# The last group's output turned by TensorE and stored in two transfers

## The chip, the cores and the metric

One core of a Trainium2 chip (trn2) runs the kernel. The metric is the device time of one execution in microseconds; the time of a kernel is the median of its runs.

## The reference

The kernel computes three stages on 8192 tokens of width 192. `x` is [2, 4096, 192]. The input and output of every stage are f32.

```python
w = softmax(weight_gen)                    # [2, 4096, 8 heads, 7 taps], over the taps
out = einsum('bshk,bskhg->bshg', w, x_unf) # x_unf: each token's last 7 tokens, 24 columns a head
x = out.reshape(8192, 192)
h = x @ moe_w_in;   x = (max(h, 0) ** 2) @ moe_w_out        # 192 -> 2048 -> 192
h = x @ moe2_w_in;  x = (h * sigmoid(1.702 * h)) @ moe2_w_out  # 192 -> 2048 -> 192
```

The result is [8192, 192].

## The kernel before

**Tiles.** Token `64 * p + s` lives on partition `p` (128 partitions, 64 tokens each). A group is 4 consecutive tokens of every partition, 512 tokens in all; there are 16 groups. For the matmuls a group's activations are turned so that the 192 features lie on partitions and the 512 tokens are columns. 192 features are 128 "main" rows and 64 "rest" rows.

**Arithmetic.** Each matmul operand is split into a high and a low part in `fp32r`, and products are summed from high times high, low times high and high times low. A "pair" step covers two 128-wide chunks of the 2048 hidden features: `hidden_product` or the first half of `both_products` (L765 to L808) fills the PSUM tile `hidden`, ScalarE (L497 to L513) and VectorE (L618 to L620) make `g_hi` and `g_lo` from it, and two steps later the output product adds them into `acc`. One `acc` per layer has two PSUM banks: bank 0 is the main part (features 0 to 127 by 512 tokens), bank 1 the rest part. In bank 1 rows 0 to 63 and rows 64 to 127 hold two halves of the sum for the same 64 features, which have to be added.

**Order of the work.** The order is written out by hand: `opening`, a loop of 14 `a_round`, and `closing` (L76 to L91), as lists of steps that every engine walks through in its own way. Engines meet at semaphores. `closing` ends with six pairs of the last group in the second layer and the step "out" of that group; TensorE's last two output products (`output_product`, L739 to L753) run with no hidden product beside them.

**The output.** The step "out" waits for the last output product of its group (`g_used`). VectorE turns the main bank by 32 x 32 blocks into `work` (L637); ScalarE copies the upper half of the rest bank (L542); VectorE adds the halves (L639) and turns the sum (L642). A 32 x 32 turn puts 32 features of 4 tokens beside each other, so `store` (L344) writes blocks of 32 partitions, each with runs of 32 f32 (128 bytes): 24 transfers of 16 KB for a group. For the groups before the last all 24 are issued on SP's queue while TensorE works on the next group. For the last group SP issues 12 and ScalarE's queue 12; of each, 8 wait for the main turn (L637) and 4 for the turn of the rest (L642). SP then waits until everything has landed.

**Names.** `first` is the SBUF buffer of the first layer's ReLU (used until the first layer's last pair), `ident` the f32 identity matrix that GpSimd builds at the start, `minus` its negative, and `attn` the attention result, which TensorE turns for the first two groups through `ident` (L876, `x_product`).

Of the kernel before, what the change touches and what calls it, by code (L numbers as in the profile page):

```python
# [8 lines left out]
ALU = mybir.AluOpType  # L9
ACT = mybir.ActivationFunctionType  # L10
AX = mybir.AxisListType

P = 128
# [32 lines left out]
def other(what, g, x=GELU, acc=GELU, after=None):  # L46
    return Step(what, g, None, None, None, None, x, acc, after)
# [30 lines left out]
def closing(i):  # L78


    n = FIRST_N + 16 * i
    steps = [pair(i + 1, n + p, p % 2, p + 4, RELU2) for p in range(4)]
    steps += [pair(i, n + 4 + p, p % 2, p, GELU) for p in range(3)]
    steps += [other("fold", i + 1, x=RELU2, acc=RELU2, after=n + 3)]
    steps += [other("split", i + 1, x=RELU2, acc=RELU2, after=n + 3)]
    steps += [pair(i, n + 7 + p, (p + 1) % 2, p + 3, GELU) for p in range(5)]
    steps += [pair(i + 1, n + 12 + p, p % 2, p, GELU, x=RELU2, acc=RELU2) for p in range(2)]
    steps += [other("out", i, after=n + 11)]
    steps += [pair(i + 1, n + 14 + p, p % 2, p + 2, GELU, x=RELU2, acc=RELU2) for p in range(6)]
    steps += [other("out", i + 1, acc=RELU2, after=n + 19)]  # L90
    return steps  # L91


def build(nc, x, weight_gen, w_ins, w_outs, out):
# [18 lines left out]
    with ExitStack() as ctx:  # L113
        def sb(name, shape, dt=F32):
            return ctx.enter_context(nc.sbuf_tensor(name, shape, dt))
# [4 lines left out]
        def sem(name):  # L120
            return ctx.enter_context(nc.semaphore(name))
# [23 lines left out]
        ident = sb("ident", [P, P])  # L145
        minus = sb("minus", [P, P], F32R)
        table = sb("table", [P, 1])
        turnstile = sb("turnstile", [P, 1])
        sums_of = sb("sums_of", [P, TG * H])

        upper = raw[0:HALF, 0, :]
        rest = raw[0:HALF, 1, :]
# [51 lines left out]
        out_turned = sem("out_turned")  # L204
        out_ready = sem("out_ready")
        table_in = sem("table_in")

# [163 lines left out]
        @block.sync  # L373
        def _(sp):
            sp.sem_inc(out_done, STORES)


            sp.dma_start(probs[:, 0:TG * LOGITS], wg_dram[:, 0:TG * LOGITS]).then_inc(logits_in[0], 16)
            for p0, p1 in HALOS[:2]:
                load_halo(sp, p0, p1)  # L380

            def load_piece(q):
                kind, layer, part = pieces[q]
                if kind == "out":
                    src = w_outs[layer].rearrange("(c p) d -> p c d", p=P)[:, 4 * part:4 * part + 4, :]
                    sp.dma_start(piece_raw(q), src).then_inc(piece_in[q % 4], 16)
                    return
                cols = slice(1024 * part, 1024 * part + 1024)
                if kind == "in":
                    sp.dma_start(piece_raw(q), w_ins[layer][0:P, cols]).then_inc(piece_in[q % 4], 16)  # L390
                    return
                for r in range(2):
                    sp.dma_start(piece_raw(q)[HALF * r:HALF * r + HALF, :],
                                 w_ins[layer][P:D, cols]).then_inc(piece_in[q % 4], 16)

            sp.wait_ge(halo_in, 16 * 5)
            for q in range(2):
                load_piece(q)
            sp.dma_start(probs[:, TG * LOGITS:2 * TG * LOGITS],
                         wg_dram[:, TG * LOGITS:2 * TG * LOGITS]).then_inc(logits_in[1], 16)  # L400
            for q in range(2, 4):
                load_piece(q)
            sp.dma_start(window[:, PAD + TG:, :].rearrange("p t d -> p (t d)"),
                         x_dram[:, TG * D:2 * TG * D]).then_inc(window_in, 16)
            sp.dma_start(probs[:, 2 * TG * LOGITS:], wg_dram[:, 2 * TG * LOGITS:]).then_inc(logits_in[2], 16)
            for q in range(4, 16):
                piece_split(sp, q - 4)
                load_piece(q)

            def load_window(at):  # L410
                sp.dma_start(window[:, 0:TG + PAD, :].rearrange("p t d -> p (t d)"),
                             x_dram[:, at]).then_inc(window_in, 16)

            def shuffle(g):

                sp.wait_ge(x_turned, g - 1)
                for q in range(4):
                    for a in range(6):
                        row = QUAD * a if a < 4 else QUAD * (a - 2)
                        src = turned[QUAD * q:QUAD * q + QUAD, P * a:P * a + P]  # L420
                        sp.dma_start(raw[row:row + QUAD, a // 4, P * q:P * q + P], src).then_inc(raw_in, 16)  # L421

            FIRST = (2 * TG - PAD) * D
            sp.wait_ge(attn_ready, 2)
            load_window(slice(FIRST, FIRST + (TG + PAD) * D))
            with sp.Fori(0, ROUNDS - 1) as i:
                shuffle(i + 2)
                load_window(bass.ds(i * (TG * D) + FIRST + TG * D, (TG + PAD) * D))
                sp.wait_ge(out_ready, i + 2)
                store(sp, i, (3, 2, 1, 0))  # L430
            shuffle(GROUPS - 1)
            for g in range(ROUNDS - 1, GROUPS - 1):
                sp.wait_ge(out_ready, g + 2)
                store(sp, g, (3, 2, 1, 0))
            sp.wait_ge(out_turned, GROUPS)
            store(sp, GROUPS - 1, (3, 2), (0, 1, 2, 3))
            sp.wait_ge(out_ready, GROUPS + 1)
            store(sp, GROUPS - 1, (3, 2), (4, 5))
            sp.wait_ge(out_done, STORES * (GROUPS + 1))

        @block.gpsimd
        def _(pool):
            nc.gpsimd.memset(window[0:1, 0:PAD, :], 0.0).then_inc(zeroed, 1)
            nc.gpsimd.memset(window[HALF:HALF + 1, 0:PAD, :], 0.0).then_inc(zeroed, 1)
            pool.wait_ge(zeroed, 2)
            nc.gpsimd.memset(ident[:], 0.0).then_inc(consts, 1)
            pool.wait_ge(consts, 1)
            nc.gpsimd.affine_select(out=ident[:], in_=ident[:], compare_op=ALU.not_equal, fill=1.0,
                                    base=0, pattern=[[-1, P]], channel_multiplier=1).then_inc(consts, 1)
            pool.wait_ge(consts, 2)  # L450
            nc.gpsimd.tensor_scalar_mul(minus[:], ident[:], -1.0).then_inc(consts, 1)

            def lo_piece(q):
                pool.wait_ge(piece_hi, q + 1)
                before = sum(lo_ops(r) for r in BY_POOL if r < q)
                split_piece_lo(nc.gpsimd, q, piece_lo_pool, before)
                if pieces[q][0] == "rest":
                    pool.wait_ge(piece_lo_pool, before + 2)

            for q in BY_POOL:  # L460
                lo_piece(q)
# [12 lines left out]
        def x_arrived(eng, s):  # L474
            if isinstance(s.g, int):
                eng.wait_ge(x_product_done, s.g + 1)
            else:
                eng.wait_ge(raw_in, (s.g - 1) * SHUFFLES)

        def by_half(plane):  # L480
            return plane.rearrange("p (b n) -> p b n", b=2)
# [2 lines left out]
        def _(act):  # L484
# [30 lines left out]
            def do(s, opened=False):  # L515
# [23 lines left out]
                elif s.what == "out":  # L539
                    act.wait_ge(g_used, s.after + 1)  # L540
                    act.wait_ge(out_summed, s.g + 1)
                    nc.scalar.activation(out_upper, acc[s.acc][HALF:P, 1, :], ACT.Copy).then_inc(out_copied, 1)  # L542

            act.sem_inc(out_summed, 1)
            act.sem_inc(out_ready, 1)
# [28 lines left out]
                        act.wait_ge(table_in, i + 1)  # L574
            for s in closing(ROUNDS):
                do(s)
            act.wait_ge(out_turned, GROUPS)
            store(act, GROUPS - 1, (1, 0), (0, 1, 2, 3))
            act.wait_ge(out_ready, GROUPS + 1)
            store(act, GROUPS - 1, (1, 0), (4, 5))  # L580

        @block.vector
        def _(dve):
# [39 lines left out]
            def do(s, opened=False):  # L623
# [10 lines left out]
                elif s.what == "out":  # L634
# [5 lines left out]
                                            ALU.add).then_inc(out_summed, 1)  # L640
                    dve.wait_ge(out_summed, s.g + 2)
                    nc.vector.transpose(out_tokens[0:HALF, N:], out_rest).then_inc(out_ready, 1)  # L642
                elif s.what == "fold":
                    dve.wait_ge(upper_copied, s.g + 1)
                    if not opened:
# [64 lines left out]
        def _(pe):  # L710
# [29 lines left out]
            def output_product(s):  # L740


                for c in range(2):
# [3 lines left out]
                    main, rest2 = acc[s.acc][:, 0, :], acc[s.acc][:, 1, :]  # L747
                    nc.tensor.matmul(main, w[:, 0:P], hi, start=begin, stop=False)
                    nc.tensor.matmul(main, w[:, 0:P], lo, start=False, stop=False)
                    nc.tensor.matmul(main, w[:, 2 * P:], hi, start=False, stop=end)  # L750
                    nc.tensor.matmul(rest2, w[:, P:2 * P], hi, start=begin, stop=False)
                    last = nc.tensor.matmul(rest2, w[:, P:2 * P], lo, start=False, stop=end)
                last.then_inc(g_used, 1)  # L753

            def output_free(s, opened):
# [162 lines left out]
                output_product(s)  # L918


# [1 line left out]
_INS = ["x", "weight_gen", "moe_w_in", "moe_w_out", "moe2_w_in", "moe2_w_out"]  # L922

# [18 lines left out]
```

## Time and profile before

| | us |
|---|---|
| median of 3 runs | 1142.45 |
| lowest and highest | 1141.87 and 1142.80 |
| the profiled execution, its own time | 1141.39 |
| its span, from first to last instruction | 1139.6 |

TensorE is busy for 98% of the span, VectorE 64%, ScalarE 59%, GpSimd 1%. The table is read like this: the profiled execution is one run of its own, 1.06 us below the median, and its span leaves out 1.79 us around the first and the last instruction. Sums made on the profile's clock are made against the span.

### The profile page before, as it was taken

The numbers are of one execution on the slowest core, as the hardware profiler recorded it, in microseconds if no ns is written. First come the engines' busy times: TensorE is split into PE (matmuls) and PEld (weight loads), VectorE is DVE, ScalarE is ACT, GpSimd is POOL, SyncE is SP. The second block draws the span as 40 slices with busy tenths as digits, with TensorE's granted clock in tenths as the row PEclk, the third lists the DMA queues.
The fourth block names the chain that finished last, engine by engine and source line by source line (L and its number), as shares of the span: only waits on it lengthen the run. The fifth ranks groups of instructions, "written<-read, shape, count | busy, mean of one in ns | idle before, by whom it ended". The sixth has DMA issues, their size and how long they took to land.

```text
span 1139.6 us, 25321 instructions
## 1 busy us (share of the span) xinstructions
PE 1118.2 (98%) x9750; PEld 921.7 (81%) x9750; DVE 725.6 (64%) x874; ACT 668.4 (59%) x711; POOL 9.1 (1%) x13
## 2 busy tenths in 40 slices
PE   5999999999999999999999999999999999999997
PEld 3898888888888888888888888888888888888885
DVE  6887584765847568485675847658485685845432
ACT  4975655556556565665556565565655656555553
POOL 1020000000000000000000000000000000000000
PEclk9999999999999999999999999999999999999999
DMA  7220101001010010101001010010101001000001
GB/s 241 75 91 7 44 14 48 14 10 44 8 48 14 20 40 7 44 14 48 14 8 43 11 48 14 12 44 7 47 14 45 17 6 43 14 14 15 1 7 22
DMA packets 79809, 36.44 MB, mean 32 GB/s; under 512 B 61358, under 2 KB 76462, under 8 KB 79660
## 3 DMA queue, kind: packets, MB, share of 16 engines
q1 hardware_dynamic: 77822, 35.27, 11.7%
q10 hardware_dynamic: 1966, 0.88, 0.3%
q8 instruction: 15, 0.25, 0.1%
q14 instruction: 6, 0.05, 0.0%
HBM read 24.30 MB, written 6.29 MB: 27 GB/s over the span
## 4 chain that ended last, share of the span: by engine, by line
PE 92%; DVE 3%; ACT 1%; SPq 1%; DMA 1%; issue 1%; ACTq 0%; DVEq 0%
PE hidden L787 38%; PE acc L798 19%; PE acc L806 19%; PE acc L802 10%; PE hidden L791 5%; SPq L421 1%; DVE attn L341 1%; DVE g_lo L620 1%; PE hidden L864 1%; DMA window<-x 0%; DVE term L313 0%; DMA work<-moe_w_in 0%; ACT first L497 0%; ACT gate L506 0%; ACT g_hi L502 0%
## 5 line engine op out<-in xcount | busy, mean ns | idle before, releaser
L787 PE MATMUL hidden<-xin,win 64*128 64x512 f32 x4064 | 658.0, 386 | 0.0
L798 PE MATMUL acc<-g_hi,wout 64*128 64x512 f32 x2032 | 542.5, 386 | 0.6 <-DVE g_lo L620 0.6
L787 PEld LDWEIGHTS hidden<-xin,win 64*128 64x128 f32 x4064 | 474.5, 184 | 77.9
L620 DVE TENSOR_TENSOR g_lo<-gate,g_hi 128x1024 fp32r<-128x1024 f32 x256 | 314.5, 1229 | 233.7 <-ACT g_hi L513 227.7
L798 PEld LDWEIGHTS acc<-g_hi,wout 64*128 64x128 f32 x2032 | 373.4, 184 | 40.7 <-DVE g_lo L620 2.1
L806 PE MATMUL acc<-g_lo,wout 64*128 64x512 f32 x1016 | 311.7, 386 | 0.0
L802 PE MATMUL acc<-g_lo,wout 64*128 64x512 f32 x1016 | 311.3, 386 | 0.0
L806 PE MATMUL acc<-g_hi,wout 64*128 64x512 f32 x1016 | 311.2, 386 | 0.0
L497 ACT ACTIVATE first<-hidden 128x1024 f32<-128x1024 f32 x128 | 131.5, 1027 | 201.2 <-PE hidden L787 199.0
L509 ACT ACTIVATE gate<-hidden 128x1024 f32<-128x1024 f32 x128 | 131.2, 1025 | 194.4 <-PE hidden L787 191.9
L806 PEld LDWEIGHTS acc<-g_hi,wout 64*128 64x128 f32 x1016 | 186.9, 184 | 19.6
L802 PEld LDWEIGHTS acc<-g_lo,wout 64*128 64x128 f32 x1016 | 186.9, 184 | 19.6
L806 PEld LDWEIGHTS acc<-g_lo,wout 64*128 64x128 f32 x1016 | 186.7, 184 | 19.5
L618 DVE CAST g_hi<-gate 128x1024 fp32r<-128x1024 f32 x122 | 84.5, 692 | 124.4 <-ACT gate L506 124.4
L506 ACT ACTIVATE gate<-first 128x1024 f32<-128x1024 f32 x128 | 135.9, 1062 | 6.1
L513 ACT ACTIVATE g_hi<-gate 128x1024 fp32r<-128x1024 f32 x128 | 135.9, 1062 | 4.1
L791 PE MATMUL hidden<-xin,tail 64*128 64x512 f32 x508 | 99.5, 386 | 0.0
L313 DVE TENSOR_TENSOR term<-window,probs 128x768 f32<-128x768 f32 x96 | 91.5, 954 | 4.3
L341 DVE TENSOR_TENSOR attn<-attn,term 128x768 f32<-128x768 f32 x96 | 91.3, 951 | 0.0
L791 PEld LDWEIGHTS hidden<-xin,tail 64*128 64x128 f32 x508 | 48.2, 184 | 9.7
L521 ACT ACTIVATE xin<-raw 128x512 fp32r<-128x512 f32 x14 | 8.9, 632 | 35.1 <-DMA raw<-term 35.1
L629 DVE TENSOR_TENSOR xin<-raw,xin 128x512 fp32r<-128x512 f32 x14 | 9.7, 692 | 26.8 <-ACT xin L521 26.8
(80 smaller groups left out, 351.0 us busy)
## 6 DMA issues: line engine op xcount, KB each, us to landing
window<-x SPq DMA_DIRECT2D x14, 960.0 KB, 4.8
out<-work SPq DMA_DIRECT2D x372, 16.0 KB, 1.4
raw<-term SPq DMA_DIRECT2D x336, 16.0 KB, 1.8
work<-moe_w_out SPq DMA_DIRECT2D x8, 384.0 KB, 4.2
work<-moe_w_in SPq DMA_DIRECT2D x4, 512.0 KB, 4.0
work<-moe_w_in SPq DMA_DIRECT2D x8, 256.0 KB, 4.4
probs<-weight_gen SPq DMA_DIRECT2D x1, 1568.0 KB, 11.7
window<-x ACTq DMA_DIRECT2D x1, 384.0 KB, 3.6
```

Source lines behind the costliest of these rows:

```text
L313: return eng.tensor_tensor(dst.rearrange("p t (h g) -> p t h g", h=H), xs, w.to_broadcast([P, t1 - t0, H, G]), ALU.mult)
L341: last = nc.vector.tensor_tensor(total, total, term[:, k % 2, :, :], ALU.add)
L497: nc.scalar.activation(first[:, s.k, :], hidden_of(s), ACT.Relu).then_inc(hidden_taken, 1)
L506: nc.scalar.activation(gate[:, s.k, :], first[:, s.k, :], ACT.Square).then_inc(squared, 1)
L509: nc.scalar.activation(gate[:, s.k, :], hidden_of(s), ACT.Gelu_apprx_sigmoid).then_inc(hidden_taken, 1)
L513: nc.scalar.activation(g_hi[:, s.k, :], gate[:, s.k, :], ACT.Copy).then_inc(hi_done[GELU], 1)
L620: nc.vector.tensor_tensor(g_lo[:, s.k, :], gate[:, s.k, :], g_hi[:, s.k, :], ALU.subtract).then_inc(g_ready, 1)
L787: return nc.tensor.matmul(hidden[:, s.k, chunk, :], w[rows, wi, odd if chunk else even], xt[rows, xi, :], start=start, stop=stop)
L791: return nc.tensor.matmul(hidden[:, s.k, chunk, :], last_lo[rows, s.j, :], xt[rows, xi, :], start=False, stop=False)
L798: return nc.tensor.matmul(acc[b.acc][:, 0, :], wo[rows, 2 * b.j + c, wcols], g_hi[rows, b.k, c * N:(c + 1) * N], start=start, stop=False)
L802: return nc.tensor.matmul(acc[b.acc][:, 0, :], wo[rows, 2 * b.j + c, 0:P], g_lo[rows, b.k, c * N:(c + 1) * N], start=False, stop=stop)
L806: return nc.tensor.matmul(acc[b.acc][:, 1, :], wo[rows, 2 * b.j + c, P:2 * P], g[rows, b.k, c * N:(c + 1) * N], start=start, stop=stop)
```

## The change

Only the last group's output is changed; the groups before it are stored as they were.

- GpSimd builds one more constant, `fold_eye` = `ident[:, 0:64]` + `ident[:, 64:128]`, a 128 x 64 matrix that picks a row and the row 64 below it.
- The last group's step is now "last". TensorE signals `main_done` at the last matmul of the main bank, which is the third from the end of its output products. ScalarE copies the main bank into `first`, VectorE the rest bank; both copies reorder the columns from (block of 32, token, 32) to (token, 128).
- TensorE then makes, for each of the 4 tokens, a transpose of the main part (128 columns, through `ident`) and a matmul of the rest part with `fold_eye` (64 columns), which turns it and adds the two halves. They land in `hidden` as 128 partitions by 192 features a token.
- ScalarE copies tokens 0 and 1 out of PSUM and stores them in one transfer; VectorE copies tokens 2 and 3 and SP stores them. Each transfer has 128 rows of 1536 bytes.

```diff
@@ closing
-    steps += [other("out", i + 1, acc=RELU2, after=n + 19)]
+    steps += [other("last", i + 1, acc=RELU2, after=n + 19)]
@@ build
+        fold_eye = sb("fold_eye", [P, HALF])
+        last_main = first[:, 0, 0:N]
+        last_rest = first[:, 0, N:2 * N]
+        last_tokens = first[:, 1, 0:TG * D].rearrange("p (t d) -> p t d", d=D)
+        last_dram = out.rearrange("(p g t) d -> g p t d", p=P, t=TG)[T // TG - 1]
@@ SP
-            sp.wait_ge(out_turned, GROUPS)
-            store(sp, GROUPS - 1, (3, 2), (0, 1, 2, 3))
-            sp.wait_ge(out_ready, GROUPS + 1)
-            store(sp, GROUPS - 1, (3, 2), (4, 5))
-            sp.wait_ge(out_done, STORES * (GROUPS + 1))
+            sp.wait_ge(upper_out, 1)
+            sp.dma_start(last_dram[:, 2:4, :], last_tokens[:, 2:4, :]).then_inc(out_done, 16)
+            sp.wait_ge(out_done, STORES * GROUPS + 32)
@@ GpSimd
+            pool.wait_ge(consts, 3)
+            nc.gpsimd.tensor_tensor(fold_eye[:], ident[:, 0:HALF], ident[:, HALF:P], ALU.add).then_inc(consts, 1)
@@ helpers
+        def by_column(plane):
+            return plane.rearrange("p (q t n) -> p t q n", t=TG, n=QUAD)
+        def by_token(plane):
+            return plane.rearrange("p (t q n) -> p t q n", t=TG, n=QUAD)
@@ ScalarE
+                elif s.what == "last":
+                    act.wait_ge(main_done, 1)
+                    nc.scalar.activation(by_token(last_main), by_column(acc[s.acc][:, 0, :]),
+                                         ACT.Copy).then_inc(main_copied, 1)
+                    act.wait_ge(tokens_summed, 1)
+                    nc.scalar.activation(last_tokens[:, 0:2, :], hidden[:, 0, :, 0:D], ACT.Copy).then_inc(lower_out, 1)
...
-            act.wait_ge(out_turned, GROUPS)
-            store(act, GROUPS - 1, (1, 0), (0, 1, 2, 3))
-            act.wait_ge(out_ready, GROUPS + 1)
-            store(act, GROUPS - 1, (1, 0), (4, 5))
+            act.wait_ge(lower_out, 1)
+            act.dma_start(last_dram[:, 0:2, :], last_tokens[:, 0:2, :]).then_inc(out_done, 16)
@@ VectorE
+                elif s.what == "last":
+                    dve.wait_ge(g_used, s.after + 1)
+                    nc.vector.tensor_copy(by_token(last_rest), by_column(acc[s.acc][:, 1, :])).then_inc(rest_copied, 1)
+                    dve.wait_ge(tokens_summed, 2)
+                    nc.vector.tensor_copy(last_tokens[:, 2:4, :], hidden[:, 1, :, 0:D]).then_inc(upper_out, 1)
@@ TensorE, output_product
-                    nc.tensor.matmul(main, w[:, 2 * P:], hi, start=False, stop=end)
+                    main_last = nc.tensor.matmul(main, w[:, 2 * P:], hi, start=False, stop=end)
...
+                    if end and s.g == GROUPS - 1:
+                        main_last.then_inc(main_done, 1)
@@ TensorE, after the last output product
+            pe.wait_ge(main_copied, 1)
+            for t in range(TG):
+                nc.tensor.matmul(hidden[:, t // 2, t % 2, 0:P], last_main[:, t * P:t * P + P], ident[:],
+                                 is_transpose=True, start=True, stop=True)
+            pe.wait_ge(consts, 4)
+            pe.wait_ge(rest_copied, 1)
+            for t in range(TG):
+                last = nc.tensor.matmul(hidden[:, t // 2, t % 2, P:D], last_rest[:, t * P:t * P + P], fold_eye[:],
+                                        start=True, stop=True)
+                if t % 2:
+                    last.then_inc(tokens_summed, 1)
```

TensorE at the end of the program, before (five matmuls are one chunk's output product; L750 is the last one of the main bank):

```order
L748 MATMUL acc<-g_hi,wout 128x512
L749 MATMUL acc<-g_lo,wout 128x512
L750 MATMUL acc<-g_hi,wout 128x512
L751 MATMUL acc<-g_hi,wout 128x512
L752 MATMUL acc<-g_lo,wout 128x512
L113 UNCONDITIONAL_BRANCH
```

The same place in the changed kernel (lines are 28 higher, L778 signals `main_done`):

```order
L776 MATMUL acc<-g_hi,wout 128x512
L777 MATMUL acc<-g_lo,wout 128x512
L778 MATMUL acc<-g_hi,wout 128x512
L779 MATMUL acc<-g_hi,wout 128x512
L780 MATMUL acc<-g_lo,wout 128x512
L953 MATMUL hidden<-ident,first 128x128 [waits main_copied]
L953 MATMUL hidden<-ident,first 128x128 x3
L958 MATMUL hidden<-fold_eye,first 128x64 [waits rest_copied,consts]
L958 MATMUL hidden<-fold_eye,first 128x64 x3
L113 UNCONDITIONAL_BRANCH
```

Eight instructions are added behind the last output product, with two waits; nothing ahead of them has moved.

ScalarE at the end, before (the pair's two activations, the copy of the rest's upper half, twelve stores):

```order
L509 ACTIVATE gate<-hidden 128x1024 [waits g_ready,hidden_done]
L513 ACTIVATE g_hi<-gate 128x1024 [waits g_used,hidden_taken]
L542 ACTIVATE work<-acc 64x512 [waits out_summed,g_used]
L355 DMA out<-work 32x4x32 [waits out_turned]
L355 DMA out<-work 32x4x32 x7
L355 DMA out<-work 32x4x32 [waits out_ready]
L355 DMA out<-work 32x4x32 x3
```

And in the changed kernel:

```order
L528 ACTIVATE gate<-hidden 128x1024 [waits g_ready,hidden_done]
L532 ACTIVATE g_hi<-gate 128x1024 [waits g_used,hidden_taken]
L564 ACTIVATE first<-acc 128x512 [waits main_done]
L567 ACTIVATE first<-hidden 128x384 [waits tokens_summed]
L603 DMA out<-first 128x384 [waits lower_out]
```

One copy became two and twelve stores became one; VectorE's three instructions L637, L639 and L642 became the two copies L668 and L670 in the same way, and SP's twelve stores one.

## Rows read from the trace of the kernel before

**Rows 1.** The page: busy us, share of the span, instructions of each engine.
```profile
PE 1118.2 (98%) x9750; PEld 921.7 (81%) x9750; DVE 725.6 (64%) x874; ACT 668.4 (59%) x711; POOL 9.1 (1%) x13
```

**Rows 2.** The chain that ended last, 1128 us on: start us, us, what.
```profile
1130.92 0.23 PE acc L750
1131.14 0.23 PE acc L751
1131.37 0.24 PE acc L752
1131.61 0.02 issue
1131.63 0.72 DVE work L637
```

**Rows 3.** Timeline of all engines at the end: start us, us, engine, line, operation.
```profile
1130.76 0.39 PE L750 MATMUL acc<-g_hi,wout 128*128 128x512 f32 x1
...
1131.21 0.39 PE L752 MATMUL acc<-g_lo,wout 128*128 128x512 f32 x1
1131.63 0.59 ACT L542 ACTIVATE work<-acc 64x512 f32<-64x512 f32 x1 [3.97 <-PE acc L752]
1131.63 0.72 DVE L637 STREAM_TRANSPOSE work<-acc 128x512 f32<-128x512 f32 x1 [2.71 <-PE acc L752]
1132.27 0.67 DVE L639 TENSOR_TENSOR work<-acc,work 64x512 f32<-64x512 f32 x1
1132.38 5.55 SPq L355 DMA_DIRECT2D out<-work  x12
1132.38 5.69 ACTq L355 DMA_DIRECT2D out<-work  x12
1132.97 0.70 DVE L642 STREAM_TRANSPOSE work<-work 64x512 f32<-64x512 f32 x1
```

**Rows 4.** The stores' issues from 1131 us on: ns min/median/max, then landing.
```profile
L355 ACTq DMA_DIRECT2D out<-work x12: 378/453/455, 1132.4 to 1137.6; - x12
...
DMA to landing us min/median/max: 1.4/1.5/1.7
```

**Rows 5.** SP's waits in the same stretch: us in total, times, longest.
```profile
SPq L355 <- DVE work L637: 15.0, 1, 15.0
```

**Rows 6.** Stretches: us, busy and count by engine, granted clock, DMA share, GB/s.
```profile
606.00:607.00 1.00, 1.00 (x12) 0.80 (x12) 0.73 (x2) 1.00 (x2) 0.00 (x0) 1.00 1.03 430
1132.40:1133.00 0.60, 0.00 (x0) 0.00 (x0) 0.57 (x2) 0.00 (x0) 0.00 (x0) 1.00 0.00 0
1133.00:1135.00 2.00, 0.00 (x0) 0.00 (x0) 0.68 (x1) 0.00 (x0) 0.00 (x0) 1.00 0.42 66
1135.50:1136.00 0.50, 0.00 (x0) 0.00 (x0) 0.00 (x0) 0.00 (x0) 0.00 (x0) 0.68 0.41 66
1136.00:1137.50 1.50, 0.00 (x0) 0.00 (x0) 0.00 (x0) 0.00 (x0) 0.00 (x0) 0.50 0.42 67
```

**Rows 7.** Groups of instructions by shape, whole run: count, busy us, mean ns, idle before.
```profile
L637 DVE STREAM_TRANSPOSE work<-acc 128x512 f32<-128x512 f32 x16 | 11.3, 709 | 2.7 <-PE acc L752 2.7
L639 DVE TENSOR_TENSOR work<-acc,work 64x512 f32<-64x512 f32 x16 | 10.3, 645 | 0.0
L313 DVE TENSOR_TENSOR term<-window,probs 128x768 f32<-128x768 f32 x96 | 91.5, 954 | 4.3
L629 DVE TENSOR_TENSOR xin<-raw,xin 128x512 fp32r<-128x512 f32 x14 | 9.7, 692 | 26.8 <-ACT xin L521 26.8
L534 ACT ACTIVATE xin<-acc 128x512 fp32r<-128x512 f32 x16 | 9.3, 583 | 0.1
L304 ACT ACTIVATE wout<-acc 128x512 fp32r<-128x512 f32 x1 | 0.6, 598 | 0.0
L306 ACT ACTIVATE wout<-acc 128x256 fp32r<-128x256 f32 x1 | 0.4, 377 | 0.0
```

**Rows 8.** Timeline, TensorE after a wait for VectorE's L620.
```profile
1127.69 1.23 DVE L620 TENSOR_TENSOR g_lo<-gate,g_hi 128x1024 fp32r<-128x1024 f32 x1 [3.08 <-ACT g_hi L513]
...
1129.07 0.47 PE L748 MATMUL acc<-g_hi,wout 128*128 128x512 f32 x1
```

**Rows 9.** Timeline, TensorE's plain f32 records: transposes by L876, identity products by L864.
```profile
21.92 0.87 PE L876 MATMUL acc<-ident,attn 64*128 64x64 f32 x17
...
18.18 0.48 PE L864 MATMUL acc<-work,ident 128*128 128x384 f32 x1
...
18.68 0.81 PE L864 MATMUL acc<-work,ident 128*128 128x384 f32 x2
```

**Rows 10.** L876 alone: ns min/median/max of one, first and last start.
```profile
L876 PE MATMUL acc<-ident,attn x34: 221/223/320, 21.9 to 52.8; 64*128 64x64 f32 x34
```

**Rows 11.** Timeline of weight loads: two of 128 x 128 behind each other.
```profile
1126.35 0.19 PEld L748 LDWEIGHTS acc<-g_hi,wout 128*128 128x128 f32 x1 [0.35 <-issue]
1126.45 0.19 PEld L749 LDWEIGHTS acc<-g_lo,wout 128*128 128x128 f32 x1
```

**Rows 12.** DMA issues at 600 to 606 us: KB each, us to landing.
```profile
window<-x SPq DMA_DIRECT2D x1, 960.0 KB, 4.9
```

**Rows 13.** Timeline of GpSimd.
```profile
3.77 0.53 POOL L451 TENSOR_SCALAR minus<-ident 128x128 fp32r<-128x128 f32 x1
68.83 1.65 POOL L271 TENSOR_TENSOR wout<-work,wout 128x512 fp32r<-128x512 f32 x1 [64.52 <-ACT wout L253]
```

More of the change, by code:

```diff
@@ L206, in build @@
         table_in = sem("table_in")
+        main_done = sem("main_done")
+        main_copied = sem("main_copied")
+        rest_copied = sem("rest_copied")
+        tokens_summed = sem("tokens_summed")
+        lower_out = sem("lower_out")
+        upper_out = sem("upper_out")
         pieces = [("in", RELU2, 0), ("rest", RELU2, 0), ("out", RELU2, 0), ("in", RELU2, 1),
```

## The prediction

> **What bounds the kernel now.** I read the page first: TensorE is busy for 98% of the span [rows 1]. Nothing that the change adds stands ahead of TensorE's last output product, so all of that stays as it is, and only the tail behind it can move. The chain that ended last shows where the tail begins: the last matmul (L752) ends at 1131.61, and from there the chain is VectorE's L637 [rows 2]. The timeline gives the rest [rows 3]: both queues issue their first store at 1132.38, and issue twelve each, until 1137.93 (SP) and 1138.07 (ScalarE's). VectorE's last turn ends at 1133.67, when each queue is at its third or fourth store, so it is not the computing that holds the tail up, but issuing. A store takes 453 ns to issue, and lands 1.4 to 1.7 us after its issue began [rows 4]. While they go out the DMA engines are busy for 0.42 of the time only, at 66 GB/s [rows 6].
>
> The tail before, from 1131.60 to 1139.60, thus is: hand-over 0.03; main turn 0.72; hand-over 0.03; from the first issue to the start of the last on ScalarE's queue 5.69 - 0.45 = 5.24; landing 1.6; closing of the program 1139.60 - (1137.62 + 1.6) = 0.38. Sum 8.00 us.
>
> **The change part by part.**
>
> *Main copy (ScalarE).* It no longer waits for L752, but for the last matmul of the main bank, which begins at 1130.76 and ends at 1131.15 [rows 3]. ScalarE has waited for 3.97 us by then [rows 3], so nothing is late behind the new wait. A PSUM copy of 128x512 on ScalarE takes 0.583 to 0.598 us [rows 7]: 1131.18 to 1131.77. It runs beside TensorE's last two matmuls.
>
> *Four transposes (TensorE).* An engine wakes 0.03 us after another's end in most rows, but TensorE's L748 began at 1129.07, 0.15 us after VectorE's L620 ended at 1128.92 [rows 8]; I take 0.15 for both of TensorE's waits. What a plain f32 record of 128 columns costs in a row of its like isn't in the trace, so I bound it. Low end: the transposes L876, of 64 columns and half the rows, start (0.87 - 0.22) / 16 = 0.04 us apart [rows 9, 10]. High end: the identity products L864 of 384 columns start 0.81 - 0.48 = 0.33 apart [rows 9], which is 0.11 for 128 columns if it goes by columns; two 128 x 128 weight loads start 0.10 apart [rows 11]. I take 0.11 each: 1131.92 to 1132.36 with the four issued. That is before the rest copy lets the next matmuls go, so the main branch costs nothing. Its cover is only 0.1 us thick: each 0.03 us more for a transpose and the branch is late.
>
> *Rest copy (VectorE).* It waits for L752 as L637 did, and starts at 1131.63. VectorE's PSUM reads of 512 columns take 0.645 to 0.709 us [rows 7]; 0.68 in the middle: until 1132.31.
>
> *Fold (TensorE).* Four matmuls, not transposes: L864 shows that such an f32 product makes two records, x2 for one instruction [rows 9], so eight records of 64 columns. By columns L864 gives 0.055, the weight load 0.10; I take 0.10, since every record here brings its own load. Start 1132.46. The fourth record (tokens 0 and 1) ends 3 x 0.10 + 0.22 later [rows 10], at 1132.98, the eighth (tokens 2 and 3) at 1133.38.
>
> *Copies out.* ScalarE, 384 columns, between L306 (256: 0.377) and L304 (512: 0.598) [rows 7]: 0.49, until 1133.50; issue at 1133.53. VectorE: L313 takes 954 ns for 768 columns and L629 692 for 512 [rows 7], so a column is (954 - 692) / 256 = 1.02 ns, and 0.68 less 128 columns is 0.55, from 1133.41 to 1133.96. SP issues at 1133.99; it has idled for 15.0 us before its stores already [rows 5], so nothing is queued ahead.
>
> *The two transfers* are 197 KB each. A 16 KB store lands in 1.5, of which the bytes take little: at full share the DMA engines moved 430 GB/s [rows 6], and 66 GB/s cost 0.42 of their time, so 16 KB of 128-byte runs are 0.10. 197 KB at 430 GB/s are 0.46. Landing = 1.5 - 0.10 + 0.46 = 1.86, and the other transfer, issued 0.46 earlier, can still hold the engines for a while; 2.0. High end: the only large transfer that went alone, a load of 960 KB, landed after 4.9 us [rows 12], of which 983 / 430 = 2.3 are bytes; its fixed 2.6 + 0.46 gives 3.1. Low end 1.5. I take 2.0, as the fixed part of a store to memory is nearer to stores than to a load.
> The Trainium skill (DMA: Bandwidth & Descriptors, Anatomy of one DMA — SWDGE (gpsimd) path) gives about 2.0 us fixed plus bytes at 436 GB/s, so 2.45 here and 0.45 less gain. The 16 KB stores, for which it would make 2.04, landed in 1.5, so the row decides.
>
> *Clock.* After the last matmul the granted clock stays at 1.00 (2.4 GHz) past 1135.0, and falls to 0.50 (1.2 GHz) between 1135.5 and 1136 [rows 6]. The new matmuls follow after a gap of 0.3 us and end by 1133.4, so they run at 2.4 GHz.
>
> *`fold_eye` on GpSimd* costs nothing: GpSimd is idle from 4.30 to 68.83 [rows 13], and TensorE's and ScalarE's first waits are for the constants before it.
>
> **The sum.** Tail after = 0.03 + 0.68 (rest copy) + 0.15 + 0.92 (fold: 7 x 0.10 + 0.22) + 0.03 + 0.55 (copy out) + 0.03 + 2.0 + 0.38 = 4.77 us, against 8.00. That is 3.23 less: span 1136.4, the profiled execution's own time 1141.39 - 3.23 = 1138.2. The median of the runs stands 1.06 above that execution; on it the forecast is 1142.45 - 3.23 = **1139.2 us**. A measurement of this kernel can tell some 0.2% from no change, 2.3 us; the forecast is 0.28%, so not far beyond it.
>
> **The rivals.**
>
> 1. *The large stores land like the large load.* With 3.1 instead of 2.0 the gain is 2.1: 1140.3 us, no change that can be told. For it: they are the only transfers of this size. Against: the fixed part of a load was read while other work ran beside it, and the stores of the tail show 1.4 to 1.7.
> 2. *TensorE's small matmuls don't overlap.* If each of the twelve records waits for the one before, they cost their whole duration, 0.22 for 64 columns [rows 10] and some 0.25 for 128. The transposes then end at 1131.92 + 1.0 = 1132.9, the fold begins there, and its eighth record ends at 1132.9 + 8 x 0.22 = 1134.7 instead of 1133.4: gain 3.2 - 1.3 = 1.9, 1140.5 us, no change that can be told. Against it: seventeen records of L876 took 0.87 together, not 17 x 0.22.
> The Trainium skill (TensorE: Matmul & The Clock Gate, Part 4: PE-mode transpose) gives 275 to 390 ns for one 128 x 128 transpose, which speaks for this rival if it is a cost per transpose and not the latency of one; L876's rows agree with latency.
> 3. *Slower: a transfer goes through one DMA engine.* If the 128 rows of a transfer were given to one engine instead of sixteen, its rate would be 430 / 16 = 27 GB/s, and 197 KB would take 7.3 us instead of 0.46. The tail would be 6.8 longer than forecast: slower by 3.6, 1146.1 us. It decides once the bytes take 5.5 us more than forecast, so only with one engine; with two it is +3.2, even with before. Against: the load, also 128 rows, keeps all engines busy, share 1.03 [rows 6].
>
> **How the numbers follow.** Chances: the forecast, a gain between 2.3 and 4.1, 0.75; rival 1 0.10; rival 2 0.09; rival 3 0.02; 0.04 for something at the start or in the stream that costs or gives more than a us or two. The low end of the forecast is the fold at L876's 0.04 a record (-0.4) and the landing at 1.5 (-0.5): 1138.3, and runs scatter by 0.4 to 0.6 around the median: 1138.0. The high end takes in rivals 1 and 2 with that scatter, 1141.0. Faster by over 0.2%: 0.75; within 0.2%: 0.21; slower by over 0.2%: 0.04.
>
> **What would show it.** In the changed profile: the main copy starts near 1131.2 and is over before VectorE's rest copy; L953's four records lie ahead of the rest copy's end; L958's eight span 0.9 us from about 1132.5; the two issues stand at about 1133.5 and 1134.0; SP waits about 2 us for the landing; the span is near 1136.4 and everything ahead of 1131.6 is unchanged. L958 spanning 1.8 or more speaks for rival 2, a landing of 3 or more for rival 1. The forecast is wrong if the tail behind L780 is longer than 5.7 us.

## The result and the profile after

The changed kernel takes 1139.1 us (median of 6 runs, 1137.39 to 1140.33), the kernel before 1142.41 us (6 runs, 1141.54 to 1143.05). The ratio is 0.9973, with a 95% interval from 0.9963 to 0.9983: 3.1 us faster, between 1.9 and 4.2. The forecast was 1139.2 us. The whole interval lies below 1, but the smallest gain that it allows, 1.9 us, is a little short of the 0.2% (2.3 us) that the forecast took as the bound. By the medians alone the difference is 3.3 us; here and below the ratio is an estimate of its own, and the two can be some tenths of a us apart.

The profiled execution took 1138.9 us, with a span of 1137.1 against 1139.6. That is only 2.5 us less, while the forecast for this execution was 3.2. The chain that ended last tells where the rest went (start us, us, what):

```profile
1131.51 0.24 PE acc L778
1131.75 0.02 issue
1131.78 0.60 ACT first L564
1132.38 0.04 issue
1132.43 0.66 PE hidden L953 x4
1133.08 1.09 PE hidden L958 x8
1134.17 0.02 issue
1134.20 0.56 DVE first L670
```

In place of VectorE's turn [rows 2] the chain now runs through ScalarE's copy, the transposes, the fold (the products with `fold_eye`) and VectorE's copy out. (The run with two transposes, below, shows that one step of this chain is misread.) The timeline of the same stretch, all engines (start us, us, engine, line, operation):

```profile
1131.78 0.60 ACT L564 ACTIVATE first<-acc 128x512 f32<-128x512 f32 x1 [3.53 <-PE acc L778]
1131.81 0.40 PE L780 MATMUL acc<-g_lo,wout 128*128 128x512 f32 x1
1132.25 0.69 DVE L668 COPY first<-acc 128x512 f32<-128x512 f32 x1 [2.74 <-PE acc L780]
...
1132.43 0.66 PE L953 MATMUL hidden<-ident,first 128*128 128x128 f32 x4 [0.22 <-ACT first L564]
...
1133.08 1.08 PE L958 MATMUL hidden<-fold_eye,first 128*128 128x64 f32 x8
1133.75 0.49 ACT L567 ACTIVATE first<-hidden 128x384 f32<-128x384 f32 x1 [1.38 <-PE hidden L958]
1134.20 0.56 DVE L670 COPY first<-hidden 128x384 f32<-128x384 f32 x1 [1.26 <-PE hidden L958]
1134.27 0.36 ACTq L603 DMA_DIRECT2D out<-first  x1
1134.78 0.35 SPq L448 DMA_DIRECT2D out<-first  x1
```

The last output product (L780) ends at 1132.21, where it was 1131.60 [rows 3]. So this execution came 0.61 us later to the place where the change begins. From there to the end of the span it took 1137.1 - 1132.21 = 4.89 us, where it was 8.00. I call the part up to there the head and the part from there on the tail. The tail is 3.1 us shorter, the head 0.6 longer.

Where the 3.1 us come from can be read off the rows. The last queue's first issue now begins 2.57 us after the last output product (1134.78 - 1132.21) and not 0.77 (1132.38 - 1131.61): 1.8 us more of computing. The 5.24 us from the first to the last issue of a queue are gone. The landing takes 1.9 for 1.6. Together 1.8 - 5.2 + 0.3 = -3.1. The experiments have to say whether the head belongs to the change.

The landing of the two transfers (issue, queue, count, KB, us to landing), and SP's wait for them:

```profile
out<-first ACTq DMA_DIRECT2D x1, 192.0 KB, 1.9
out<-first SPq DMA_DIRECT2D x1, 192.0 KB, 1.9
```

```profile
SPq L448 <- DVE first L670: 17.0, 1, 17.0
SPq L113 <- DMA out<-first: 1.6, 1, 1.6
```

While the bytes move, the DMA engines are used in full. In the tail before they moved 66 GB/s at a share of 0.42 [rows 6] (columns as there, the last two are share and GB/s):

```profile
1135.50:1136.00 0.50, 0.00 (x0) 0.00 (x0) 0.00 (x0) 0.00 (x0) 0.00 (x0) 1.00 1.02 372
```

### The profile page after: what moved, and what is told of

Its sections match the earlier page's. It is cut to its first block, busy times and chain, and to the rows that moved or that the text cites. A ratio compares the mean times of both kernels' runs of the same rounds, so it can differ in the third digit from the quotient of the medians.

```text
span 1137.1 us, 25323 instructions
## 1 busy us (share of the span) xinstructions
PE 1120.2 (99%) x9762; PEld 923.2 (81%) x9762; DVE 724.8 (64%) x873; ACT 668.9 (59%) x712; POOL 9.7 (1%) x14
## 4 chain that ended last, share of the span: by engine, by line
PE 93%; DVE 3%; ACT 1%; SPq 1%; DMA 1%; issue 1%; ACTq 0%; DVEq 0%
PE hidden L817 38%; PE acc L828 19%; PE acc L836 19%; PE acc L832 10%; PE hidden L821 5%; SPq L433 1%; DVE attn L353 1%; DVE g_lo L643 1%; PE hidden L894 1%; DMA window<-x 1%; DVE term L325 0%; DMA work<-moe_w_in 0%; ACT first L516 0%; ACT gate L525 0%; ACT g_hi L521 0%
```

## The experiments

Two things changed at once in the transfers: how many are issued (24 to 2) and how long their runs are (128 to 1536 bytes). The two theories are *the number of issues* and *the length of runs*. Beside them stands the question of the head: *scatter* or *a cost of the change*. In all profiles I read the same two numbers: the end of the last output product (head), and from there to the end of the span (tail). The tail hardly scatters (4.86 to 4.94 in the four profiles that have the changed kernel's tail), so it is the finer measure. Of each other version there is one profile, of the last one two.

### The changed kernel again

> The changed kernel once more, on the same chip as the three beside it. The profile has shown a tail of 4.9 us behind TensorE's last output product where it was 8.0, and TensorE reaching that point 0.6 us later than in the profile of before. Theory A (the later point is scatter of the first loads, in every kernel alike): the last output product ends anywhere between 1131.4 and 1132.5 here, and the gain over the kernel before is 3.1 us in the median (ratio 0.9973). Theory B (the added operation on GpSimd or the shifted code costs 0.6 at the start): the last output product again ends at 1132.2 or later, and the gain stays at 2.5 (0.9978).

Measured: 1139.65 us against 1142.18, ratio 0.9972 (0.9962 to 0.9982). Its profile has the tail of the first one, at another place:

```profile
1133.65 0.39 PE L780 MATMUL acc<-g_lo,wout 128*128 128x512 f32 x1
...
1136.61 0.35 SPq L448 DMA_DIRECT2D out<-first  x1
```

The last output product ends at 1134.04, outside the stretch that theory A allowed, and the span is 1138.9: a tail of 4.86. The head is 1.8 us later than in the first profile of the very same kernel. So the head scatters by more than the 0.6 in question. By the medians the gain is 2.5 us and by the ratio 3.2, so the times of this run alone can't tell 3.1 (theory A) from 2.5 (theory B). The granted clock shows a part of the late head (engines' busy times, then clock, share and GB/s, this execution):

```profile
10.00:30.00 20.00, 16.79 (x55) 9.22 (x56) 14.91 (x22) 11.57 (x16) 0.00 (x0) 0.89 0.84 268
30.00:60.00 30.00, 29.95 (x259) 26.57 (x259) 25.55 (x30) 26.67 (x30) 0.00 (x0) 0.96 0.25 72
```

In the first profile both stretches stood at 1.00. Here the clock lay at its lower level (1.2 GHz) for a part of each: it stood at 1.00 until 25.5 us, at 0.60 on average from 25.5 to 26, at 0.50 from 26 to 32 and at 1.00 again from 33 on. TensorE had waited 0.80 and 0.87 us just before, but in the first profile, where the clock stayed, it waited 0.80 and 0.85 at the same place; so what makes it fall isn't shown.

The spans of the single executions bound what the change does to the head on average, since a tail of 3.1 us less should show in them in full. The 20 executions of the changed kernel in this run and in the one with the late `fold_eye` below span 1137.36 us on average, the 47 of the kernel before beside them 1140.40: 3.0 less, give or take 0.5. That is an estimate, as the tail of the kernel before was read in one profile only. It leaves 0.1 us for a later head and hardly room for 0.6.

### Half of the stores of the kernel before

```diff
-            store(sp, GROUPS - 1, (3, 2), (0, 1, 2, 3))
+            store(sp, GROUPS - 1, (3,), (0, 1, 2, 3))
...
-            store(act, GROUPS - 1, (1, 0), (0, 1, 2, 3))
+            store(act, GROUPS - 1, (1,), (0, 1, 2, 3))
```

and the same for blocks 4 and 5.

> The kernel before with 6 instead of 12 stores of the last group on each queue; half of that group's output is not written. Theory 'number of issues': 6 x 0.455 = 2.7 us faster than before. Rival 'computing or landing sets the end' (the turns on VectorE, the landing of the last store): less than 0.5 us faster.

Measured: 1139.38 us against 1142.18, ratio 0.9974 (0.9965 to 0.9984). From its timeline:

```profile
1131.80 0.39 PE L752 MATMUL acc<-g_lo,wout 128*128 128x512 f32 x1
...
1132.97 2.70 SPq L355 DMA_DIRECT2D out<-work  x6
1132.97 2.80 ACTq L355 DMA_DIRECT2D out<-work  x6
1133.57 0.70 DVE L642 STREAM_TRANSPOSE work<-work 64x512 f32<-64x512 f32 x1
```

The last output product ends at 1132.19 and the span is 1137.4, so the tail is 5.21: 2.8 us less for 6 issues less on each queue, 0.47 each. This kernel leaves out half of the group's output, but nothing of the computing ahead of the stores changed. This shows that the tail before was bound by issuing, as the forecast read from [rows 3, 4]. But it takes away bytes too, so it can't say what the length of runs does.

### The two transfers cut into sixteen, long runs kept

```diff
-            sp.dma_start(last_dram[:, 2:4, :], last_tokens[:, 2:4, :]).then_inc(out_done, 16)
+            for r in range(0, P, 16):
+                sp.dma_start(last_dram[r:r + 16, 2:4, :], last_tokens[r:r + 16, 2:4, :]).then_inc(out_done, 16)
```

and the same on ScalarE's queue.

> The changed kernel with each of its two transfers cut into 8 of 16 partitions (24 KB), runs of 1536 bytes kept. Theory 'number of issues': each queue issues 7 more at 0.36 to 0.45 us, the last lands in about 1.5: 2.2 to 2.8 us slower than the changed kernel, 0.5 to 1.0 faster than before. Rival 'length of runs' (the gain came from runs of 1536 bytes in place of 128): within 0.3 us of the changed kernel.

Measured: 1141.59 us against 1142.18, ratio 0.9997 (0.9988 to 1.0006): nearly all of the gain is gone (0.6 us are left by the medians, 0.3 by the ratio). From its timeline:

```profile
1130.87 0.40 PE L782 MATMUL acc<-g_lo,wout 128*128 128x512 f32 x1
...
1133.33 3.64 ACTq L605 DMA_DIRECT2D out<-first  x8
1133.84 3.61 SPq L449 DMA_DIRECT2D out<-first  x8
```

The last output product ends at 1131.27 and the span is 1139.0, so the tail is 7.73: 2.8 us more than the changed kernel, just above the 2.2 to 2.8 that the issues were expected to cost. In the times it is 1.9 us slower than the changed kernel beside it, a little under them. The runs are the same 1536 bytes. SP's issues alone:

```profile
L449 SPq DMA_DIRECT2D out<-first x8: 329/428/429, 1133.8 to 1137.0; - x8
```

Against the kernel before, the first of these issues begins 1.8 us later behind the last output product (2.57 for 0.77), and from the first to the last it takes 3.2 us for 5.2. These two terms and a landing 0.1 longer give -0.1 of the measured -0.3. So nothing to speak of is left for the length of runs: alone it gives next to nothing.

### Two transfers in runs of 128 bytes

```diff
+        spaced = first[:, 1, 0:24 * 40].rearrange("p (n c) -> p n c", c=40)
...
-            sp.dma_start(last_dram[:, 2:4, :], last_tokens[:, 2:4, :]).then_inc(out_done, 16)
+            sp.dma_start(last_dram[:, 2:4, :].rearrange("p t (a c) -> p (t a) c", c=QUAD), spaced[:, 12:24, 0:QUAD]).then_inc(out_done, 16)
```

and the same on ScalarE's queue; the two copies out of PSUM write into `spaced`.

> The changed kernel with its two transfers of 192 KB, but in runs of 128 bytes (the copies put every 32 columns 40 apart, so that the runs can't be joined). Theory 'number of issues': only the bytes' own time grows, 1536 runs a transfer instead of 128. In the kernel before 16 KB of 128-byte runs cost 0.10 us of the DMA engines' time (66 GB/s at a share of 0.42), so a transfer costs 1.25 instead of 0.5, and both together 2.5 instead of 1.0: the tail grows by 0.8 to 1.6 us, and the kernel stays 1.7 to 2.5 faster than the one before. Rival 'length of runs': the gain over the kernel before is lost, 3 us slower than the changed kernel.

Measured: 1140.62 us against 1142.27, ratio 0.9988 (0.9979 to 0.9997): 1.4 us faster than before (0.3 to 2.4), 1.65 by the medians. The last output product ends at 1130.85 and the span is 1137.2, so the tail is 6.35: 1.46 more than the changed kernel, inside the 0.8 to 1.6 expected by the number of issues; the gain in the times, by either figure, lies a little below that theory's 1.7 to 2.5, and far from a lost gain. The issues, their landing, and the engines while the bytes moved:

```profile
1132.92 0.41 ACTq L605 DMA_DIRECT2D out<-first  x1
1133.43 0.40 SPq L449 DMA_DIRECT2D out<-first  x1
```

```profile
out<-first ACTq DMA_DIRECT2D x1, 192.0 KB, 2.7
out<-first SPq DMA_DIRECT2D x1, 192.0 KB, 3.4
```

```profile
1134.00:1136.00 2.00, 0.00 (x0) 0.00 (x0) 0.00 (x0) 0.00 (x0) 0.00 (x0) 0.50 0.98 159
```

The DMA engines are full at 159 GB/s, against 372 with long runs. The granted clock of TensorE is 0.50 here and was 1.00 there, but that is not the reason: before, the stores moved 66 GB/s at a share of 0.42 at a clock of 1.00 and 67 at 0.42 at 0.50 [rows 6], which is the same 157 to 160 for full engines. So the length of runs counts once the issues are gone: 1.5 us more of landing for the transfer that ends the kernel, since the bytes now are the bound.

The four corners, as tails in us:

| | runs of 128 bytes | runs of 1536 bytes |
|---|---|---|
| 24 (left) or 16 (right) issues | 8.00 (before) | 7.73 |
| 2 issues | 6.35 | 4.89 (the change) |

Neither half of the change makes it. Long runs with many issues gain 0.3, few issues with short runs 1.65, both together 3.1. The corner at the upper right has 16 issues and not 24, so its 0.3 is, if anything, kind to the long runs. All three new corners pay the 1.8 us of longer computing ahead of SP's first issue. No run here keeps VectorE's turns and joins their stores into fewer transfers of 128-byte runs, so whether TensorE's turning was needed for the gain stays open.

### Two of the four transposes left out

```diff
-            for t in range(TG):
+            for t in (0, 2):
                 nc.tensor.matmul(hidden[:, t // 2, t % 2, 0:P], last_main[:, t * P:t * P + P], ident[:],
```

> The changed kernel with two of the four transposes of the main part left out, so half of the main columns of the last group aren't turned. It tells which branch sets the start of the fold. If the rest copy binds (VectorE's copy end plus 0.14), the first fold record starts 0.14 after the copy's end as before, about 0.83 after the copy's start. If the transposes bind, it starts 0.26 earlier, before the copy can be used, which the wait forbids; so a start under 0.80 after the copy's start would speak for them, and 0.83 for the rest copy. The tail stays at 4.9 in the first case.

There is one execution of this kernel, the profiled one. Its timeline:

```profile
1132.42 0.69 DVE L668 COPY first<-acc 128x512 f32<-128x512 f32 x1 [2.73 <-PE acc L780]
1132.61 0.44 PE L953 MATMUL hidden<-ident,first 128*128 128x128 f32 x2 [0.23 <-ACT first L564]
1133.26 1.08 PE L958 MATMUL hidden<-fold_eye,first 128*128 128x64 f32 x8 [0.21 <-DVE first L668]
```

The fold begins 1133.26 - 1132.42 = 0.84 after the start of VectorE's copy, as with all four (1133.08 - 1132.25 = 0.83). If the transposes had held the fold back, it would have come earlier with two of them. The tail is 1137.3 - 1132.38 = 4.92. So the copy of the rest bank sets the start of the fold, and the four transposes hide beside it. The chain of the changed kernel, which goes back through L953, misreads this: there the modelled end of the last transpose and the start of the fold fell together.

### `fold_eye` built late

```diff
-            pool.wait_ge(consts, 3)
-            nc.gpsimd.tensor_tensor(fold_eye[:], ident[:, 0:HALF], ident[:, HALF:P], ALU.add).then_inc(consts, 1)
...
             for q in BY_POOL:
                 lo_piece(q)
+            pool.wait_ge(consts, 3)
+            nc.gpsimd.tensor_tensor(fold_eye[:], ident[:, 0:HALF], ident[:, HALF:P], ALU.add).then_inc(consts, 1)
```

> The changed kernel with fold_eye built by GpSimd after its weight pieces, some 75 us in, instead of at 4.6 us. Theory A (scatter of the first loads): same as the changed kernel, ratio to before 0.9965 to 0.998, and a last output product ending anywhere between 1131.2 and 1134. Theory B (the operation costs 0.6 at the start): 0.6 us faster than the changed kernel, ratio under 0.9968.

Measured: 1139.06 us against 1142.27, ratio 0.9973 (0.9964 to 0.9982), the same as the changed kernel's 0.9972. Its last output product ends at 1134.06, as late as the latest seen, with the operation out of the way, and the granted clock was 0.89 from 10 to 30 us as in the run of the changed kernel above. The operation on GpSimd costs nothing that these runs can tell; their intervals are 1 us wide to either side, so on the times alone 0.6 us isn't excluded. The traces speak against it more plainly. In the first profile the operation takes 0.32 us from 4.64 on, while the chain to TensorE's first matmul runs through two loads that land at 7.61 and 11.04:

```profile
1.80 5.81 DMA window<-x
7.61 0.02 issue
7.62 3.42 DMA work<-moe_w_in
```

### The rest bank first: a version that may beat both

```diff
+            def last_product(s):
+                main, rest2 = acc[s.acc][:, 0, :], acc[s.acc][:, 1, :]
+                for part in ("rest", "main"):
+                    for c in range(2):
...
+                        if part == "rest":
+                            nc.tensor.matmul(rest2, w[:, P:2 * P], hi, start=False, stop=False)
+                            last = nc.tensor.matmul(rest2, w[:, P:2 * P], lo, start=False, stop=end)
...
+                    last.then_inc(rest_bank_done if part == "rest" else g_used, 1)
...
+            for t in range(TG):
+                last = nc.tensor.matmul(acc[GELU][:, 0, HALF * t:HALF * t + HALF],
+                                        last_rest[0:HALF, t * P:t * P + P], ident[0:HALF, 0:HALF],
+                                        is_transpose=True, start=True, stop=True)
+            last.then_inc(rest_turned, 1)
```

ScalarE copies the upper half as soon as the rest bank is done, VectorE adds it into the lower half, and the f32 products with `fold_eye` are gone. ScalarE copies the main bank in two halves of 256 columns.

> A version that may beat both. The last output product does the rest bank first, so ScalarE's copy of the upper half and VectorE's add lie beside TensorE's six main matmuls; the rest is then turned by four transposes of 64 columns, with no f32 product and no fold matrix; the main bank is copied in two halves by ScalarE, with the turns of two tokens behind each; the rest columns are copied out while the main columns are turned. If TensorE's small records cost 0.13 per transpose as in the changed kernel's profile, the last copy begins 1.25 us after TensorE's last output product instead of 2.0 and takes 0.42 instead of 0.56: 0.85 us less than the changed kernel, tail near 4.1. Rival (the tail is set by the landing and the bytes of two transfers issued close together): the transfers are issued earlier but collide more, and the gain is under 0.4.

> The version with the early rest bank once more, beside a kernel whose tail is that of the change. The first time its tail was 4.3 us against 4.9, since the second transfer landed in 2.2 instead of 1.9 us. Expected: tail 4.2 to 4.4, and 0.5 to 0.7 us faster than the kernel beside it; the rival (the gain of the first time was scatter ahead of the tail) has the same tail, but times equal within 0.2.

Measured, the first time: 1139.06 us beside 1139.65 of the changed kernel, ratio to before 0.9969 (0.9958 to 0.998); the second time 1138.64 beside 1139.06 of the kernel with the late `fold_eye`, ratio 0.997 (0.9957 to 0.9982). The timeline of the first:

```profile
1131.50 0.39 PE L807 MATMUL acc<-g_hi,wout 128*128 128x512 f32 x1
1131.92 0.66 ACT L568 ACTIVATE first<-acc 128x256 f32<-128x256 f32 x2 [0.79 <-PE acc L807]
1131.99 0.43 PE L982 MATMUL acc<-ident,first 64*128 64x64 f32 x4
1132.36 0.71 PE L990 MATMUL hidden<-ident,first 128*128 128x128 f32 x4
...
1133.11 0.43 DVE L681 COPY first<-hidden 128x256 f32<-128x256 f32 x1 [0.22 <-PE hidden L990]
1133.33 0.36 ACTq L609 DMA_DIRECT2D out<-first  x1
1133.56 0.35 SPq L450 DMA_DIRECT2D out<-first  x1
```

The last issue begins 1.67 us after the last output product instead of 2.57, so 0.9 was taken out of the computing. The tail is 1136.2 - 1131.89 = 4.31, and 1136.8 - 1132.52 = 4.28 the second time: 0.6 less than the change, where 0.85 and a tail near 4.1 had been expected the first time. The difference of 0.3 is in the landing:

```profile
out<-first ACTq DMA_DIRECT2D x1, 192.0 KB, 1.9
out<-first SPq DMA_DIRECT2D x1, 192.0 KB, 2.2
```

The two issues are 0.23 apart now instead of 0.51, and the second transfer lands in 2.2 us where it was 1.9; that its bytes stand behind the first's fits this but wasn't tested apart. The rival had this half right: the transfers do collide more, but the gain in the tail is above its 0.4. In the tail the version is the fastest of all. In the times it was ahead of its neighbour both times, by 0.6 and 0.4 us (expected for the second time: 0.5 to 0.7, by the rival under 0.2), but the ratios' intervals overlap, so this is not settled by the times alone.

## Why the prediction was right

The forecast was a gain of 3.2 us by a shorter tail, the first of its cases, and that is what happened. That the median came within 0.1 us of the 1139.2 is luck in part: the runs can't tell a gain to better than 1 us, and two errors in the sum, the fold and the landing, have opposite signs. The test of the mechanism is the tail, 4.89 us for 4.77. By its own steps:

- **What bounds the tail before: issuing.** Right, and shown by the half stores (0.47 us for each issue taken off a queue, against 0.453 in [rows 4]) and by the sixteen transfers.
- **Main copy.** Right: 0.60, and it began 0.03 after the end of the main bank's last matmul, beside the last two.
- **Transposes at 0.11.** A little low: the four take 0.66, of which one is 0.273 long, so they start 0.13 apart. Cover of 0.1 us was enough: at 0.13 a start a fifth could have begun at 1132.95, and the fold began at 1133.08. The run with two of them shows the same.
- **Rest copy.** 0.69 for 0.68, and TensorE's next record began 0.14 after it for 0.15.
- **Fold at 0.92.** Too low, by 0.17. Eight records, as expected, but they take 1.09:

```profile
L958 PE MATMUL hidden<-fold_eye,first x8: 275/275/294, 1133.1 to 1133.9; 128*128 128x64 f32 x8
L953 PE MATMUL hidden<-ident,first x4: 273/273/329, 1132.4 to 1132.8; 128*128 128x128 f32 x4
```

  One is 0.275 long where I took L876's 0.22, and they start (1.08 - 0.275) / 7 = 0.115 apart for 0.10. The row of 64 rows by 64 columns [rows 10] was the wrong neighbour for the length: records of 128 rows took 0.275 and 0.273 here, with 64 and with 128 columns.
- **Copy out.** 0.56 for 0.55.
- **Landing at 2.0.** 1.9. The sum 1.5 - 0.10 + 0.46 = 1.86 was nearer than what I rounded it up to. Its 430 GB/s were those of a load; at the 372 of these stores the bytes are 0.53, which leaves 1.4 for the rest of the landing, as much as the small store's 1.5 - 0.10. The Trainium skill (DMA: Bandwidth & Descriptors, Anatomy of one DMA — SWDGE (gpsimd) path), with 2.0 us fixed plus the bytes, makes it 2.45 by the estimate of the forecast. That section is about transfers issued by GpSimd, and these are issued by SP and ScalarE, so the measured 1.9 doesn't test it; the forecast set it against these stores without saying so.
- **Clock.** It stayed at 1.00 until past 1136.0, so the new matmuls ran at 2.4 GHz.

The fold's +0.17 and the landing's -0.1, with 0.05 in hand-overs and rounding, make the 4.89 for 4.77 us of tail. Of the rivals, the landing like a load (3.1) is refuted by the 1.9, and the records that don't overlap by the 0.13 and 0.115 between their starts. The Trainium skill (TensorE: Matmul & The Clock Gate, Part 4: PE-mode transpose) gives 275 to 390 ns for one 128 x 128 transpose in bf16. The 273 ns of a record, in f32, lie beside the lower figure, but they are not its cost in a row. One DMA engine for a transfer is refuted by a share of 1.02.

What failed is a sentence at the end: "everything ahead of 1131.6 is unchanged" and "the span is near 1136.4". The span was 1137.1, since the head came 0.61 later. In the ten profiles the last output product ends between 1130.85 and 1134.06, in kernels with and without `fold_eye`: 1134.04 and 1132.21 for the changed kernel itself, 1131.60 for the one before and 1132.19 for the one before with half its stores. The two latest are the two with a granted clock of 0.89 between 10 and 30 us, where it fell to 0.50 near 25.7 us and came back between 32 and 33; in a third, with 0.91, it was back by 29 us and the product ended at 1132.38. So a longer stretch at 1.2 GHz goes with the two latest, and doesn't explain all. The first loads differ too: TensorE's first matmul, which waits for one, began at 10.86 before and at 11.18 after, and anywhere up to 11.73 in the ten. Of the seven in which the clock stayed at 1.00, the one with the latest start (11.73) also ended last (1132.52), but the earliest start (10.86) ended at 1131.60 and one at 11.04 at 1130.85. So the loads can be a part of the 1.7 us between the other eight (1130.85 to 1132.52); the rest stays open.

## What to carry to other kernels

At the end of a kernel, where nothing hides them, count the transfers before their bytes: each small store cost its queue 0.45 us of issuing, and 0.10 us of the DMA engines. Here it was worth starting SP's issues 1.8 us later to leave in two transfers. Length of runs decides only after that, but then it decides 1.5 us for 393 KB; the two have to be changed together. And where a change is a few tenths of a per cent, compare stretches of the profile that begin at the same instruction: the head scattered by 3.2 us over ten profiles, the changed kernel's tail by less than 0.1 over four.

## What was not expected of the hardware

- The DMA engines were full at 159 GB/s with runs of 128 bytes and at 372 GB/s with runs of 1536 bytes, to the same memory.
- The Trainium skill (DMA: Bandwidth & Descriptors, Issuing engines are not separate DMA queues) says that issuing on several engines "will only save the time on the sequencer it takes to initiate the DMA, which is usually small relative to the DMA itself". With 16 KB a transfer it was the larger part here: 0.45 us of issuing against 0.10 us of the engines' time.
- In one execution of the changed kernel the granted clock fell to 1.2 GHz near 25.7 us and came back to 2.4 GHz between 32 and 33 us; in another of the same kernel it stayed at 2.4 GHz from 10 to 60 us. TensorE's waits just before that place were alike, 0.80 and 0.87 us in the one and 0.80 and 0.85 us in the other.
